# Attention blocks of 128 rows with a turned value product, in a fused attention, expert and max-of-three kernel

## Chip, cores and metric

One core of a Trainium2 chip. The time is device microseconds (us) of one launch, the median of several runs. TensorE (PE) multiplies, VectorE (DVE), ScalarE (ACT) and GpSimd (POOL) work on elements, SyncE (SP) issues most DMAs. Each engine works through its own instructions in order and waits on semaphores.

## The reference

Three stages, one after the other, in fp32:

```python
# attention: q, k, v are (4, 8, 576, 64), f is (4, 8, 576)
scores = q @ k.T / sqrt(64)
cum = cumsum(log(clip(f, 1e-4, 1)))            # along the 576 positions
scores = where(causal, -1e9, scores + cum[:, None] - cum[None, :])
attn = exp(scores - max); attn = attn / (sum(attn) + 1e-9)
x = (attn @ v)                                  # (2304 tokens, 512)
# experts: the one of 8 with the largest normalised logit, gated
logits = x/|x| @ (emb/|emb|).T / tau
x = gate * (relu(x @ w1[e]) @ w2[e])
# output
h = max(x @ W1, x @ W2, x @ W3); out = h @ Wout
```

## The kernel before, in words

The kernel has four blocks of engine programs: attention, routing, experts, output. The change is in the first two.

**Attention** (lines 156 to 723). 32 heads of 576 positions run one after the other; even and odd heads use two halves (p = 0, 1) of most buffers. A head is cut into six row blocks u of 96 queries. For each block:
- PE multiplies queries by keys (scores, L631 and L632: q and k are split into a high and a low fp32r part, stacked on 128 partitions), for the keys up to the diagonal.
- POOL makes the decay: cumrow, the running sum along the keys broadcast to 96 partitions, minus the query's own value (L343), and sets what lies above the diagonal of the last 96 columns to 1e9 by a select (L348).
- DVE adds scores and decay and takes the row minimum in one instruction (row_min, L411; everything has its sign turned), ACT takes the exponential and sums the rows (exponentials, L540).
- PE transposes the probabilities, 96 x 96 each, in batches of up to three into psT (L651); DVE (L461) and ACT (L570) copy the nine batches of a head to pT.

For every three row blocks there is a value product (value_product, L668): the 96 x 64 blocks of v are the weights, up to 288 columns of pT stream through, and the result is the output with 64 channels on partitions. ACT copies it (o_copy, L530), and PE turns it back (out_transposes, L678) with a weight of the output and a moving matrix that holds an identity and the eight normalised expert embeddings of that head, so that 64 outputs and 8 logits come out for each row. DVE adds 1e-9 to the row sums, inverts them (L418, L424) and scales both (L431, L435).

What sets the order: each engine's head() lists its steps u. PE runs scores three blocks ahead of the transposes, DVE the row minima two blocks ahead, ACT the exponentials one block ahead. The splits of the next head's q (ACT split_q L522, DVE q_low L393) and k (DVE k_high L388, POOL split_k L325) are put between them. POOL makes the decays of the head itself, four slots ahead at most. SP's step(k) (L280) loads q and k for head k+1, waits until the decays of head k-2 are made and loads cumrow for head k, waits for the last value product of head k-2 and loads v for head k:

```python
next_qk(k + 1, 1 - p)
sp.wait_ge(decay_ready, k * NB - NB)
load_cumrow(sp, k, p)
sp.wait_ge(pv_done, k * 2 - 2)
load_v(sp, k, p)
```

After every eighth head SP stores 576 rows of x (L254). At the start the logarithm of f (ACT L584) and the running sum (DVE L481) go through DRAM to become cumrow; the embeddings are normalised and transposed.

**Routing** (L771 to L964) works on 24 columns of 96 tokens: largest logit, one-hot, counts, each token's place among tiles of 128 by expert, the inverse table (L905, L910, L961), and the gate. Places and gates are written to DRAM one word a token (L836, L839), one DMA each; the output stage reads them. **Experts** and **output** are unchanged but for the count of those stores.

Of the kernel before, what the change touches and what calls it, by code (L numbers as in the profile page):

```python
# [20 lines left out]
F32 = mybir.dt.float32  # L21
F32R = mybir.dt.float32r
I32 = mybir.dt.int32
# [8 lines left out]
RB = 96  # L32
CH = 3
CW = CH * RB
# [14 lines left out]
def build(nc, qk, v, f, emb, tau, w1, w2, wf, out):  # L49
    d = Plan()  # L50
    d.qk, d.v, d.f, d.emb, d.tau, d.w1, d.w2, d.wf, d.out = qk, v, f, emb, tau, w1, w2, wf, out
# [3 lines left out]
    d.NB = d.S // RB  # L55
    d.NC = d.NH // d.HB * d.NB
    d.N = d.NC * RB
# [17 lines left out]
    with ExitStack() as top:  # L75
# [23 lines left out]
        d.pos_blocks = keep("pos_blocks", [RB, d.NC], U32)  # L99
        d.gate_blocks = keep("gate_blocks", [RB, d.NC])  # L100
# [12 lines left out]
        with ExitStack() as weights:  # L113
            with ExitStack() as route:
# [4 lines left out]
                d.parts = shared("logit_parts", [RB, d.NC, d.HB, d.E])  # L119
                d.logits = shared("logits", [RB, d.NC, d.E])  # L120
                d.top = shared("top", [RB, d.NC])
                d.rank = shared("rank", [RB, d.NC, d.E])
                d.first = shared("first", [RB, d.NC])

                d.onehot = shared("onehot", [RB, d.NC, d.E], BF16)
                d.ones = shared("ones", [RB, RB], BF16)
                d.before = shared("before", [RB, RB], BF16)
                d.tile_no = shared("tile_no", [1, d.NT, d.E])
                d.row_no = shared("row_no", [RB, P])
                d.all_tiles = shared("all_tiles", [RB, d.NT])  # L130
                d.token_no = shared("token_no", [RB, d.NC, 2])
                d.weight = shared("weight", [RB, d.E])
                d.ssq = shared("ssq", [RB, d.NC])
                with ExitStack() as ctx:
                    d.xall = ctx.enter_context(nc.sbuf_tensor("xall", [RB, d.NC, d.DM], F32))
                    attention(nc, d, sem)
# [19 lines left out]
def attention(nc, d, sem):  # L156
    NB, NH, D, S, E, DM = d.NB, d.NH, d.D, d.S, d.E, d.DM


    BATCHES = [(u, j, min(CH, u + 1 - j)) for u in range(NB) for j in range(0, u + 1, CH)]  # L160
    TB = len(BATCHES)
    TA, TV = TB // 2, TB - TB // 2
    assert TB % 2 == 1 and NB == 2 * CH

    def batches_through(u):
        return sum(1 for b in BATCHES if b[0] <= u)

    def opens_chunk(tb):

        return tb < 2 or BATCHES[tb][0] // CH != BATCHES[tb - 2][0] // CH  # L170
# [4 lines left out]
    ident_ready = sem("ident_ready")  # L175
    cum_ready, cum_stored, ncum_ready = sem("cum_ready"), sem("cum_stored"), sem("ncum_ready")
    zeros_ready = sem("zeros_ready")
    log_done, clip_done = sem("log_done"), sem("clip_done")
    square_done, norm_done, emb_scaled = sem("emb_square_done"), sem("emb_norm_done"), sem("emb_scaled")
    embT_done = sem("embT_done")  # L180
    cumT_done = sem("cumT_done")
    qk_loaded = [sem(f"qk_loaded{i}") for i in range(2)]
    v_loaded = [sem(f"v_loaded{i}") for i in range(2)]
    cumrow_loaded = [sem(f"cumrow_loaded{i}") for i in range(2)]
    cumcol_ready, decay_raw, decay_ready = sem("cumcol_ready"), sem("decay_raw"), sem("decay_ready")
# [3 lines left out]
    pv_done, o_copied, oT_done, x_done = sem("pv_done"), sem("o_copied"), sem("oT_done"), sem("x_done")  # L189
    const_ready = sem("const_ready")  # L190
    squared, weight_ready, route_chain = sem("squared"), sem("weight_ready"), sem("route_chain")
    enT_ready, r1 = sem("enT_ready"), sem("rowsum_chain")

    with ExitStack() as ctx:
# [7 lines left out]
        v_sb = sb("v_sb", [RB, 2, NB, D])  # L202
        cumrow = sb("cumrow", [RB, 2, S])
        cumcol = sb("cumcol", [RB, 2, NB])
        decay = sb("decay", [RB, 4, S])
        qs = sb("qs", [P, 2, S], F32R)
        kh = sb("kh", [P, 2, S], F32R)
        kl = sb("kl", [P, 2, S], F32R)
        negs = sb("negs", [RB, 3, S])
        rowmin = sb("rowmin", [RB, 3])  # L210
        prob = sb("prob", [RB, 3, S])
        rowsum = sb("rowsum", [RB, 2, NB])
        rsum = sb("rsum", [RB, 2, NB])
        pT = [sb("pT0", [RB, CH, CW]), sb("pT1", [RB, NB, CW])]
        o_sb = sb("o_sb", [D, CW])
# [3 lines left out]


        turn_en = sb("turn_en", [D, d.HB, D + E])
        ncum = sb("ncum", [RB, NB, NH])
# [3 lines left out]
        junk = sb("square_junk", [RB, DM])  # L226
# [5 lines left out]
        psO = ps("psO", [P, 512])  # L232
        psX = ps("psX", [P, 512])

        def decay_slot(p, u):
            return (NB * p + u) % 4

        def halves(x):
            return x.rearrange("p (b n) -> p b n", b=2)

# [6 lines left out]
        def load_v(eng, k, p):  # L247
            eng.dma_start(v_sb[:, p, :, :],
                          d.v[ds(k, 1), :, :].rearrange("a p (n c) -> (a p) n c", c=D)).then_inc(v_loaded[p], 16)

        def load_cumrow(eng, k, p):
            eng.dma_start(cumrow[:, p, :], d.cum_dram[ds(k, 1), :].to_broadcast([RB, S])).then_inc(cumrow_loaded[p], 16)

        def store_x(eng, b):  # L254
            eng.dma_start(d.x_dram[ds(b * S, S), :].rearrange("(n p) m -> p n m", p=RB),
                          d.xall[:, ds(b * NB, NB), :]).then_inc(d.x_stored, 16)

        with nc.Block() as block:
            @block.sync
            def _(sp):  # L260
                sp.dma_start(logf[:, :], d.f).then_inc(f_loaded, 16)
                load_qk(sp, 0, 0)
                load_qk(sp, 1, 1)
# [16 lines left out]
                def step(k, p, last=False):  # L280
                    if not last:
                        next_qk(k + 1, 1 - p)

# [1261 lines left out]
```

## Time and profile before

| | us |
|---|---|
| median of 3 runs | 1033.94 (1029.02 to 1035.24) |
| profiled execution: span | 1033.5 (the profile lists nothing around it) |
| attention, first exponential to last scaled output | 13.45 to 347.15 |
| routing, until the first gathered rows are asked for | 353.4 to 371.9 |
| experts | to about 705 |
| output | 713 to 1033.5 |

How to read it: busy times are sums over one engine; matmuls are pipelined and their ends modelled, so the pace of TensorE is read from one start to the next. "PEld" is the load of TensorE's weights. "SPq" rows are DMA issues. Idle time stands before an instruction with the engine and line that ended it.

### The profile page before, as it was taken

To read this page: it belongs to the slowest core of one execution; us is meant where nothing else is said; L and a number is where in the kernel's file an instruction comes from. 1 tells how busy PE (TensorE), PEld (TensorE's weight loads), DVE (VectorE), ACT (ScalarE), POOL (GpSimd) and SP (SyncE) were. 2 spreads that over 40 slices of the span, in tenths; PEclk is the share of its full clock that TensorE was granted. 3 is DMA by queue.
4 is the path that set the end of the run, shared out by engine and by line. 5 is a ranking of instruction groups with operands and counts; after the bars stand their busy time and mean duration, and the time that the engine had idled before them with its cause. 6 is when DMAs were issued, how large, how long until landed. Compare 5 with 4: busy or idle time off the path is not lost. (4 is left out here: it accounts for less than half of the span.)

```text
span 1033.5 us, 20379 instructions
## 1 busy us (share of the span) xinstructions
PE 960.5 (93%) x5312; PEld 791.9 (77%) x5313; DVE 512.4 (50%) x1183; ACT 435.9 (42%) x1040; POOL 407.4 (39%) x609
## 2 busy tenths in 40 slices
PE   5999999999999338999999999994999999999998
PEld 4676677677677227888888888873999999999996
DVE  4677687778677668834748850000432121212121
ACT  4566677677667603433333333342332221212111
POOL 5576666666667234645546553324010100000000
PEclk8899999899999768999999999996999999999999
DMA  5343634543634248635536651103320100000000
GB/s 135 76 112 80 144 86 108 120 110 84 149 80 132 78 56 248 223 106 162 189 113 209 208 184 41 41 31 104 120 72 21 41 22 12 21 21 11 21 11 31
DMA packets 44241, 98.43 MB, mean 95 GB/s; under 512 B 13992, under 2 KB 17064, under 8 KB 44208
## 3 DMA queue, kind: packets, MB, share of 16 engines
q1 hardware_dynamic: 37168, 80.17, 28.2%
q0 software_dynamic: 3440, 11.27, 3.6%
q10 hardware_dynamic: 3600, 6.56, 1.6%
q8 instruction: 20, 0.33, 0.1%
q14 instruction: 13, 0.11, 0.0%
HBM read 81.90 MB, written 16.08 MB: 95 GB/s over the span
## 5 line engine op out<-in xcount | busy, mean ns | idle before, releaser
L668 PE MATMUL psO<-pT,v_sb 96*64 96x288 f32 (+2 forms) x576 | 129.5, 372 | 0.6 <-ACT pT L570 0.6
L343 POOL TENSOR_SCALAR decay<-cumrow,cumcol 96x96 f32<-96x96 f32 (+2 forms) x192 | 118.9, 619 | 25.0 <-DMA cumrow<-cum_dram 13.4
L540 ACT ACTIVATE prob<-negs,rowmin 96x96 f32<-96x96 f32 (+2 forms) x192 | 109.4, 570 | 38.7 <-DVE rowmin L411 36.9
L1106 POOL TENSOR_TENSOR m_h_low<-hT,m_h_high 128x512 fp32r<-128x512 f32 x50 | 79.2, 1606 | 103.4 <-ACT hT L1154 103.4
L668 PEld LDWEIGHTS psO<-pT,v_sb 96*64 96x64 f32 x576 | 76.6, 142 | 50.3 <-issue 7.9
L411 DVE CUSTOM_DVE_ANT_0 negs<-psS,decay 96x96 f32<-96x96 f32 (+2 forms) x192 | 96.3, 502 | 32.6 <-POOL decay L348 19.4
L651 PE MATMUL psT<-ident,prob 96*96 96x96 f32 x672 | 94.3, 257 | 6.1 <-DVE pT L461 5.4
L762 DVE TENSOR_TENSOR wexp_low<-raw,wexp_high 128x1024 fp32r<-128x1024 f32 x62 | 98.8, 1596 | 2.1
L1456 PE MATMUL o_psU<-x_high,wb_high 128*128 128x384 f32 x288 | 97.5, 339 | 0.0
L1458 PE MATMUL o_psU<-x_high,wb_low 128*128 128x384 f32 x288 | 96.3, 334 | 0.0
L1457 PE MATMUL o_psU<-x_low,wb_high 128*128 128x384 f32 x288 | 96.2, 334 | 0.0
L1058 DVE CAST wexp_high<-raw 128x1024 fp32r<-128x1024 f32 x60 | 57.6, 960 | 74.0 <-PE m_psY L1206 63.6
L631 PE MATMUL psS<-kh,qs 128*96 128x288 f32 (+3 forms) x224 | 84.5, 382 | 6.2 <-DVE qs L393 3.4
L651 PEld LDWEIGHTS psT<-ident,prob 96*96 96x96 f32 x672 | 66.3, 129 | 27.2 <-issue 8.8
L1206 PE MATMUL m_psH<-wexp_high,m_x_high 128*128 x200 | 83.3, 416 | 0.9 <-DVE wexp_low L762 0.9
L1206 PE MATMUL m_psY<-wexp_high,m_h_high 128*128 x200 | 81.2, 406 | 1.3 <-ACT m_h_high L1153 1.2
L1206 PE MATMUL m_psH<-wexp_low,m_x_high 128*128 x200 | 80.7, 403 | 0.0
L1206 PE MATMUL m_psY<-wexp_low,m_h_high 128*128 x200 | 79.2, 396 | 0.0
L461 DVE COPY pT<-psT 96x288 f32<-96x288 f32 (+2 forms) x160 | 55.4, 347 | 45.3 <-PE psT L651 45.2
L1394 ACT ACTIVATE h_high<-max_so_far 128x384 fp32r<-128x384 f32 x36 | 18.9, 524 | 132.5 <-DVE max_so_far L1425 132.5
L632 PE MATMUL psS<-kl,qs 128*96 128x288 f32 (+3 forms) x224 | 71.3, 322 | 0.0
L325 POOL TENSOR_TENSOR kl<-qk_raw,kh 128x576 fp32r<-128x576 f32 x32 | 45.5, 1423 | 53.9 <-DVE kh L388 51.0
(166 smaller groups left out, 1969.9 us busy)
## 6 DMA issues: line engine op xcount, KB each, us to landing
raw<-in_w SPq DMA_DIRECT2D x64, 512.0 KB, 4.6
qk_raw<-in_qk SPq DMA_DIRECT2D x64, 288.0 KB, 4.5
cumrow<-cum_dram SPq DMA_DIRECT2D x32, 216.0 KB, 4.1
ys_dram<-y ACTq DMA_DIRECT2D x25, 256.0 KB, 2.0
v_sb<-in_v SPq DMA_DIRECT2D x32, 144.0 KB, 2.1
x_dram<-xall SPq DMA_DIRECT2D x4, 1152.0 KB, 6.8
raw<-in_wf SPq DMA_DIRECT2D x6, 768.0 KB, 4.5
out_rows_dram<-out_rows SPq DMA_DIRECT2D x18, 256.0 KB, 2.0
```

The costliest lines, as they stand in the source:

```text
L343: nc.gpsimd.tensor_scalar(decay[:, slot, 0:n], cumrow[:, p, 0:n], 1.0, cumcol[:, p, u:u + 1], ALU.mult, ALU.add).then_inc(decay_raw, 1)
L411: nc.vector.tensor_tensor_reduce(out=o, in0=a, in1=b, scale=1.0, scalar=BIG, op0=ALU.add, op1=ALU.min, accum_out=rowmin[:, s:s + 1]).then_ ...
L540: nc.scalar.activation(prob[:, u % 3, 0:n], negs[:, u % 3, 0:n], ACT.Exp, bias=rowmin[:, u % 3:u % 3 + 1], scale=-1.0, accum_out=rowsum[:, ...
L631: nc.tensor.matmul(o, q, kh[:, p, at:at + w], start=True, stop=False)
L651: last = nc.tensor.transpose(psT[0:RB, (p + tb) % 2, jj * RB:(jj + 1) * RB], prob[:, u % 3, (j + jj) * RB:(j + jj + 1) * RB], d.ident[0:RB ...
L668: last = nc.tensor.matmul(psO[0:D, at:CW], v_sb[:, p, j, :], pT[c][:, j, at:CW], start=(j == 0), stop=(j == nj - 1))
L762: eng.tensor_tensor(low, d.raw[:, q, :], high.bitcast(F32), ALU.subtract).then_inc(d.pieces_split, 1)
L1106: nc.gpsimd.tensor_tensor(hl[:, half, :], hT[:, half, :], hh[:, half, :].bitcast(F32), ALU.subtract).then_inc(h_lo, 1)
L1206: return nc.tensor.matmul(out, rows[:, c, :], cols, start=start, stop=stop)
L1456: nc.tensor.matmul(out, ah, bh, start=(c == 0), stop=False)
L1457: nc.tensor.matmul(out, ah, bl, start=False, stop=False)
L1458: last = nc.tensor.matmul(out, al, bh, start=False, stop=(c == len(pairs) - 1))
```

## The change

Row blocks have 128 queries, four of them and a tail of 64. Probability blocks become the weights and v the moving matrix of the value product, which then gives rows of queries directly; v has nine columns more: eight with v times the embeddings (made on PE for two heads at a time from a transposed v, value_logits, copied by DVE and POOL) and one of ones, which gives the row sum. The output copy, the turn through the identity and the row sums of the exponential go. The query's own decay is dropped, as it moves a whole row and falls out of the softmax; POOL makes the decay of a block with one select on cumrow, for the head after the one the others work on. SP loads q and k two heads ahead, and cumrow one. Decay, scores with decay, probabilities and their transposes have a buffer for each block. x and the tables of the routing have five columns a batch, the fifth half full, and stores are split for it.

```diff
@@ build, buffers @@
-    d.NB = d.S // RB
+    d.NB = -(-d.S // P)
...
-        v_sb = sb("v_sb", [RB, 2, NB, D])
...
+        v_sb = sb("v_sb", [P, 2, NB, W])
+        vT_sb = sb("vT_sb", [P, NB * P])
+        ven = sb("ven", [P, NB, 2, E])
...
@@ loads and stores @@
         def load_v(eng, k, p):
...
+            whole = P * (NB - 1) * D
+            eng.dma_start(v_sb[:, p, 0:NB - 1, 0:D],
+                          d.v[ds(k, 1), 0:whole].rearrange("a (p n c) -> (a p) n c", p=P, c=D)).then_inc(v_loaded[p], 16)
+            eng.dma_start(v_sb[0:TAIL, p, NB - 1, 0:D],
+                          d.v[ds(k, 1), whole:whole + TAIL * D].rearrange("a (p c) -> (a p) c", c=D)
+                          ).then_inc(v_loaded[p], 16)
+
+        def load_vT(eng, i):
+            eng.dma_start(vT_sb[:, 0:S], d.vT[ds(i, 1), :, :].rearrange("a p s -> (a p) s")).then_inc(vT_loaded, 16)
...
@@ SP @@
+                def step(k, p, count, ahead=True):
+
+                    if p == 0:
+                        sp.wait_ge(ven_done, count)
+                        load_vT(sp, count)
+                    sp.wait_ge(pv_done, NB * (k - 1))
+                    load_v(sp, k, p)
+                    if ahead:
+                        next_qk(k + 2, p)
+
+                    sp.wait_ge(decay_ready, NB * (k - 1))
                     load_cumrow(sp, k, p)
...
@@ POOL @@
+                def mask(k, p, u):
...
+                    nc.gpsimd.affine_select(out=decay[u][:, :], in_=cumrow[0:rows_of[u], p, 0:keys_of[u]],
+                                            compare_op=ALU.is_ge, fill=masked, base=u * P,
+                                            pattern=[[-1, keys_of[u]]], channel_multiplier=1).then_inc(decay_ready, 1)
...
+                def head(k, p, count, prepare=True):
+
+                    pool.wait_ge(cumrow_loaded[1 - p], 16 * (count + p))
                     for u in range(NB):
...
+                        mask(k + 1, 1 - p, u)
+                        if u == 1:
+                            ven_copy(k + 1, 1 - p, count + p)
+                        if u == 2 and prepare:
+                            split_k(k + 2, p)
...
@@ DVE @@
+                def finish(k, p):
+
+                    dve.wait_ge(pv_done, NB * (k + 1))
+                    nc.vector.tensor_scalar(rsum[:, p, :], out_blocks(p)[:, :, W - 1], 1e-9, None, ALU.add
+                                            ).then_inc(sums, 1)
...
+                def head(k, p, count, first=False, last=False, prepare=True):
                     for u in range(NB):
...
                         if u + 2 < NB:
                             row_min(k, p, u + 2)
                         elif not last:
                             row_min(k + 1, 1 - p, u + 2 - NB)
...
+                        if u in by_dve:
+                            copy(k, p, u)
+                        if u == 0 and p == 1 and not last:
+                            keep_ven(count)
+                        if u == 1 and not first:
+                            finish(k - 1, 1 - p)
+                        if u == 2 and prepare:
+                            k_high(k + 2, p, count + 1)
+                        if u == 3 and prepare:
+                            q_low(k + 2, p)
...
@@ ACT @@
                         if u + 1 < NB:
                             exponentials(k, p, u + 1)
                         elif not last:
                             exponentials(k + 1, 1 - p, 0)
...
+                        if u in by_act:
+                            copy(k, p, u)
...
+                        if u == 2 and prepare:
+                            split_q(k + 2, p, count + 1)
...
+                split_q(0, 0, 1)
                 act.wait_ge(clip_done, 1)
                 nc.scalar.activation(logf[:, :], logf[:, :], ACT.Ln).then_inc(log_done, 1)
-                split_q(0, 0, 1)
...
@@ PE @@
+                def value_product(k, p, u, count):
+
+                    m = rows_of[u]
+                    copies_done(k, u)
...
+                    for j in range(u + 1):
+                        n = rows_of[j]
+                        last = nc.tensor.matmul(psO[0:m, p, u * W:(u + 1) * W], pT[u][0:n, j * m:(j + 1) * m],
+                                                v_sb[0:n, p, j, :], start=(j == 0), stop=(j == u))
                     last.then_inc(pv_done, 1)
...
+                def value_logits(i):
...
+                    for j in range(NB):
+                        at = ven_at + j * 2 * E
+                        last = nc.tensor.matmul(psT[:, 1, at:at + 2 * E], vT_sb[:, j * P:(j + 1) * P],
+                                                en_pairs[:, ds(i % (HB // 2), 1), :].rearrange("p a e -> p (a e)"),
                                                 start=True, stop=True)
...
+                        transposes(k, p, u, count if p == 1 and not last else None)
+                        if u > 0:
+                            value_product(k, p, u - 1, count)
+                        elif not first:
+                            value_product(k - 1, 1 - p, NB - 1, count - (1 - p))
...
@@ routing, SP @@
-                    sp.dma_start(d.pos_dram.rearrange("(n p) -> p n", p=RB), pos_u[:, :].bitcast(I32)
-                                 ).then_inc(d.pos_stored, 16)
+                    for to, of in token_runs(d, d.pos_dram, pos_u):
+                        sp.dma_start(to, of.bitcast(I32)).then_inc(d.pos_stored, 16)
...
+def token_runs(d, flat, blocks):
+
+    by_batch = flat.rearrange("(b t) -> b t", t=d.S)
+    blocks = blocks[:, :].rearrange("p (b n) -> p b n", n=d.NB)
+    whole = P * (d.NB - 1)
+    return [(by_batch[:, whole:d.S].rearrange("b p -> p b"), blocks[0:TAIL, :, d.NB - 1])] + [
+        (by_batch[:, i * P:(i + 1) * P].rearrange("b p -> p b"), blocks[:, :, i]) for i in range(d.NB - 1)]
```

Here D is 64, E is 8, W is 73, TAIL is 64; by_act is (1, 3, 4), by_dve (0, 2); turned[u] is the width of a block's transposes.

## Rows read from the trace of the kernel before

**Rows 1.** The page, busy us, share of the span and instructions.

```profile
PE 960.5 (93%) x5312; PEld 791.9 (77%) x5313; DVE 512.4 (50%) x1183; ACT 435.9 (42%) x1040; POOL 407.4 (39%) x609
```

**Rows 2.** Stretches: length, busy us and instructions by engine, PEclk, DMA share, GB/s.

```profile
13.00:55.00 42.00, 39.49 (x217) 28.57 (x218) 26.23 (x96) 23.16 (x70) 27.33 (x55) 0.84 0.35 86
55.00:97.00 42.00, 41.82 (x285) 30.25 (x284) 32.39 (x120) 27.98 (x83) 29.79 (x63) 1.00 0.42 107
...
719.00:1033.50 314.50, 309.39 (x1680) 294.90 (x1680) 79.64 (x129) 69.92 (x125) 10.11 (x11) 0.99 0.11 36
```

**Rows 3.** Waits, 55 to 307 us: waiting, releaser: us in total, times, longest.

```profile
POOL decay L343 <- DMA cumrow<-cum_dram: 11.1, 3, 3.7
...
PE psT L651 <- DVE pT L461: 5.4, 3, 1.8
```

**Rows 4.** PE in order of time, one head: start, us, line.

```profile
129.92 0.40 PE L631 MATMUL psS<-kh,qs 128*96 128x384 f32 x1
...
131.25 2.65 PE L668 MATMUL psO<-pT,v_sb 96*64 96x288 f32 x12
133.82 0.37 PE L631 MATMUL psS<-kh,qs 128*96 128x288 f32 x1
...
135.00 0.72 PE L678 MATMUL psX<-turn_en,o_sb 64*96 x6
135.66 0.54 PE L651 MATMUL psT<-ident,prob 96*96 96x96 f32 x4
136.12 1.19 PE L668 MATMUL psO<-pT,v_sb 96*64 96x288 f32 x6
...
139.47 0.39 PE L631 MATMUL psS<-kh,qs 128*96 128x384 f32 x1
```

**Rows 5.** Chain that ended last, output stage: start, us.

```profile
747.23 0.44 PE o_psX L1449 x4
```

**Rows 6.** SP's DMA issues of one head; then, of cumrow's tile, issue to landing.

```profile
134.06 0.32 SPq L248 DMA_DIRECT2D v_sb<-in_v  x1
134.63 1.12 SPq L244 DMA_DIRECT2D qk_raw<-in_qk  x2
136.03 0.34 SPq L252 DMA_DIRECT2D cumrow<-cum_dram  x1
...
DMA to landing us min/median/max: 2.7/4.1/7.1
```

**Rows 7.** Instructions by shape, 0 to 520 us: busy us, mean ns, idle before.

```profile
L348 POOL TENSOR_SCALAR_AFFINE_SELECT decay<-decay 96x96 f32<-96x96 f32 x192 | 51.3, 267 | 32.5 <-POOL decay L343 31.8 <-DVE rowmin L411 0.7
L393 DVE SCALAR_TENSOR_TENSOR qs<-qk_raw,qs 64x576 fp32r<-64x576 f32 x32 | 49.9, 1560 | 1.2 <-ACT qs L522 0.3
L325 POOL TENSOR_TENSOR kl<-qk_raw,kh 128x576 fp32r<-128x576 f32 x32 | 45.5, 1423 | 53.9 <-DVE kh L388 51.0 <-DVE rowmin L411 2.9
...
L570 ACT ACTIVATE pT<-psT 96x288 f32<-96x288 f32 x96 | 39.0, 407 | 38.9 <-PE psT L651 38.8
...
L411 DVE CUSTOM_DVE_ANT_0 negs<-psS,decay 96x96 f32<-96x96 f32 x32 | 8.1, 253 | 16.0 <-POOL decay L348 13.3 <-ACT prob L540 2.5 <-issue 0.2
```

**Rows 8.** The start in order of time.

```profile
3.23 0.68 ACT L584 ACTIVATE logf<-logf 32x576 f32<-32x576 f32 x1 [1.05 <-DVE logf L478]
...
6.60 0.68 ACT L522 ACTIVATE qs<-qk_raw 128x576 fp32r<-128x576 f32 x1 [2.69 <-DMA qk_raw<-in_qk]
...
13.45 0.37 ACT L540 ACTIVATE prob<-negs,rowmin 96x96 f32<-96x96 f32 x1 [0.93 <-DVE rowmin L411]
```

**Rows 9.** End of the attention and routing, in order of time.

```profile
346.98 0.17 DVE L435 TENSOR_TENSOR logit_parts<-psX,rsum 96x24 f32<-96x24 f32 x1
...
364.69 5.57 DVE L910 TENSOR_TENSOR row_hot<-row_of,row_no 96x768 bf16<-96x768 f32 x4
```

**Rows 10.** A wait of PE, in order of time; then the stretch after it.

```profile
199.92 0.45 PE L651 MATMUL psT<-ident,prob 96*96 96x96 f32 x3 [1.83 <-DVE pT L461]
...
201.00:206.00 5.00, 5.00 (x14) 2.40 (x13) 4.19 (x11) 2.24 (x8) 4.12 (x6) 0.53 0.00 1
```

More of the change, by code:

```diff
@@ L31 @@
 P = 128
-RB = 96
-CH = 3
-CW = CH * RB
+TAIL = 64
 G = 3
@@ L156, in attention @@
 def attention(nc, d, sem):
[L157 to L170, printed above, removed]
+    NB, NH, D, S, E, DM, HB = d.NB, d.NH, d.D, d.S, d.E, d.DM, d.HB
+    W = D + E + 1
+    by_act = (1, 3, 4)
+    by_dve = (0, 2)
+    assert NB == 5 and S == 4 * P + TAIL and HB % 2 == 0
+    rows_of = [min(P, S - u * P) for u in range(NB)]
+    keys_of = [min((u + 1) * P, S) for u in range(NB)]
+    turned = [(u + 1) * rows_of[u] for u in range(NB)]
     s_scan = sem("a_chain")
@@ L355, in _ @@
+                split_k(0, 0)
+                split_k(1, 1)
+                pool.wait_ge(cumrow_loaded[0], 16)
+                for u in range(NB):
+                    mask(0, 0, u)
+                ven_copy(0, 0, 1)
                 head(0, 0, 1)
@@ L553, in square, with head @@
                                          accum_out=d.ssq[:, ds(n, 1)]).then_inc(squared, 1)
-                def head(k, p, count, first=False, last=False, squares=None):
+                def head(k, p, count, last=False, squares=None, prepare=True):
                     for u in range(NB):
@@ new lines, in scores, with transposes @@
+                    for bank, low, w in parts:
+                        o = psS[:, at + bank, 0:w]
+                        nc.tensor.matmul(o, q, kh[:, p, low:low + w], start=True, stop=False)
+                        last = nc.tensor.matmul(o, q, kl[:, p, low:low + w], start=False, stop=True)
+                    last.then_inc(scores_done, 1)
+                def transposes(k, p, u, pair=None):
+                    m = rows_of[u]
+                    if u >= 2:
+                        copies_done(k, u - 2)
+                    elif not (isinstance(k, int) and k == 0):
+                        copies_done(k - 1, u + NB - 2)
+                    if u == 2 and pair is not None:
+                        pe.wait_ge(ven_kept, pair + 1)
+                    if u == 0 and pair is not None:
+                        value_logits(pair)
+                    pe.wait_ge(exp_done, NB * k + u + 1)
+                    hold(pe, pe_passed)
+                    for j in range(u + 1):
+                        last = nc.tensor.transpose(psT[:, (p + u) % 2, j * m:(j + 1) * m],
+                                                   prob[u][:, j * P:(j + 1) * P], d.ident[0:m, 0:m])
+                    last.then_inc(pT_done, 1)
```

519 lines of the change are left out of this document (211 added, 308 removed).

## The prediction

> **What bounds the kernel now.** I read the page's busy shares first, then the stretches, the waits of the attention, one head in order of time, and the DMA queue. TensorE is busy 93% of the span [rows 1]. By stretches its share is 94 and 99.6% in the attention (13 to 344 us, two stretches shown) and 98% in the output stage, and but for the first stretch the granted clock is near full there; the change leaves the expert and output products as they are, so only the first 372 us can move [rows 2]. Within the attention almost nothing delays TensorE: the one wait of size comes three times, 5.4 us in all, and goes back to a decay row that arrives late (POOL waits 11.1 us for cumrow, also three times) [rows 3]. One head at full clock takes 9.55 us from the product over 384 keys to the same product of the next head, 129.92 to 139.47 [rows 4]. So the attention is bound by TensorE's instruction stream, plus disturbances: its 32 heads last from the first exponential at 13.45 to the last scaled output at 347.15, 333.7 us or 10.4 a head [rows 8, 9].
>
> **The change, TensorE.** A head now has two value products (2.57, from 131.25 to 133.82, and 1.19) and two turns of the output through the identity (0.66 each, 135.00 to 135.66): 5.08 us; scores and transposes fill the other 4.47 [rows 4]. The value product turned round has 15 matmuls, two instructions each, with 73 moving columns and a weight block of probabilities. Not the columns but the weight load sets its pace: four fp32 transposes of 128 columns take 0.44, so 0.11 a load [rows 5]. Ten blocks of 128 make 20 loads, 2.2; the five of the 64-row tail I take at half, 10 x 0.06 = 0.6; starts of five groups 0.3 (an estimate from the 0.07 by which the 2.57 and 1.19 exceed a smooth stream): 3.1. The turns go; the logit product of values and embeddings is 10 loads a pair, 0.55 a head with nothing else. Scores lose 512 of 4480 streamed columns and a pair of matmuls, 0.3; transposes stay (15 x 0.11 against 21, four of which take 0.46). Sum: 4.2 + 3.1 + 0.55 = 7.85 a head against 9.55. Bounds for the turned product: 2.4 if loads hide half, 4.3 if each costs its full 0.14; neither decides, because of what follows.
>
> **DVE, ACT, POOL.** DVE is busy 32.4 of 42 us, ACT 28.0, POOL 29.8 [rows 2]. Copies of the output, four of nine copies of transposes and half the sums leave; the exponentials lose their row sums; POOL's add and its copy of columns leave, and its select grows from 96 columns (0.27, [rows 7]) to 128 to 576. No row has a select that wide. Between nothing per column and the rate of the POOL subtraction beside it (1.42 us for 576, [rows 7]) the five cost 1.4 to 4.6 us a head; I take 2.5, near the add of the same sizes that it replaces. All three engines end below 7 us a head, and hide unless a wait orders them.
>
> **The wait that does.** Before, the row cumrow of head k+1 was issued behind the load of v for head k. Now SP's step for head k is: wait for the last value product of head k-2, two loads of v, two loads of q and k for head k+2, then cumrow of head k. POOL selects head k while the others work on head k-1, and DVE takes the first row minimum of head k in step 3 of 5 of head k-1. The last product of head k-2 is in step 0 of the same head k-1. So the load has about half a head, where it had one and a half. The ring, from one end of a last value product (V4) to the next:
> - V4 to SP's first load 0.16 (133.90 to 134.06); two loads of v at 0.57, 1.14; from the qk issue to the cumrow issue 1.40 [rows 4, 6]: 2.7.
> - cumrow's landing: median 4.1, from 2.7 to 7.1 [rows 6], behind the same two qk loads; it is 288 KB now instead of 216, so 4.4 as an estimate.
> - POOL wakes 0.1, selects 128 columns 0.28, hands over 0.15; DVE's minimum 0.33; ACT's exponential 0.3 until its next start [rows 7, 8]: 1.16.
> - ACT's copy for V4 stands behind that exponential in ACT's order: 0.43 for 320 columns (0.41 for 288, [rows 7]) and 0.06 to TensorE; V4 itself 0.65 plus 0.25 until its end shows: 1.4.
> Sum 9.7 us, above TensorE's 7.85. TensorE then waits some 2 us a head: about 0.8 before block 0, 0.4 before V4, 0.4 before the 576-key product (behind DVE's split of q, 1.56, [rows 7]), and small ones. In every second head the logit product stands in this gap, nearly fills it and adds 0.2, so 9.8 on average. That is no better than 9.55: what the matmuls save turns into a wait for the DMA. Bounds from the landing: 3.5 gives 8.9, 5.0 gives 10.4.
>
> **What else moves.** The three cumrow stalls at the stores of x: the store is issued behind the cumrow of its step, so it mostly lies in slack; I charge 1.5 each, 4.5, where before each cost a stall and a slow stretch. Start: ACT splits q of head 0 before the logarithm, so the logarithm comes at about 7.3 instead of 3.23 [rows 8], and the chain logarithm, running sum, store, row load follows: 4.0 later. The first exponential is at 17.5. With 5 us for the first heads at half clock (it cost about as much before, in the stretch 13 to 55 with 0.84, [rows 2]): 17.5 + 31 x 9.8 + 5 + 4.5 = 330.8 for the first exponential of the last head; from there 7.9 to its last transpose, 1.85 for two value products, 1.15 for the finish: 341.7 against 347.15. The tail is shorter inside these (no copy, no turn). Routing has 20 columns instead of 24, about a sixth of its wide DVE instructions (5.57 for row_hot, [rows 9]): 1.3 saved; the split store of x costs 0.4. The ten position stores instead of two, some 4.5 us of issue on SP, lie beside DVE's chain, whose loads wait for later anyway; uncovered, they would cost up to 3. Net -6.4: span 1033.5 to 1027.1. The profiled execution is its span (nothing is listed around it), 0.4 us below the median of 1033.94, so I forecast 1027.
>
> **Rivals.**
> 1. The clock falls (the other side). Before, a wait of 1.83 us on TensorE was followed by a drop from 2.4 to 1.2 GHz: clock 0.53 in 201 to 206, though the engine was busy then [rows 10]. Waits of 0.3 inside a head never did it. The new idle pieces, 0.8, 0.4 and 0.4 close together, lie between. Those 5 us at 0.53 lost 2.35 us of TensorE's work; about 0.7 of such a loss finds slack in the head that follows, so a drop costs 1.7. One drop a pair: 16 x 1.7 = 27, so 1054; it decides as soon as every second pair or more drops (13, then slower than before). For it: three waits, three drops. Against it: shorter pieces. The Trainium skill, TensorE: Matmul & The Clock Gate, "A second HAM failure mode: psum-queue depth-cycling", says that short idling between groups of matmuls, if frequent, already makes the clock swing between its two levels; by that rule this rival holds. No row here shows a drop from waits below a microsecond, so the trace has not confirmed it.
> 2. The row comes in time: if cumrow lands in 2.7, its shortest, the ring is 8.0 and TensorE's 7.85 binds: 1027 - 31 x 1.7 = 974. For it: the queue is empty when SP issues. Against it: some 1010 KB of loads in a burst (144 of v, 576, 288), and the median with the same loads ahead is 4.1.
> 3. POOL's wide select runs at the upper bound, or v in pieces of 256 bytes (rows of 64 floats in a 73-wide tile, 576 of them instead of 96) delays what is queued behind it: 0.8 to 1 us more in the ring, 31 x 0.9 = 28, so 1055.
> 4. The change saves nothing on TensorE (loads at 0.14): 9.1 instead of 7.85, still below the ring: same time as my forecast, so it has no chance of its own.
>
> **How the numbers follow.** My forecast 0.45, between 1010 and 1044 by the landing (0.5 us a head is 16); clock 0.26; row in time 0.17; slow select or v 0.12. One per cent, about what a measurement of this kernel tells from no change, is 10: below 1023.6 lie 0.18 of the forecast and all of rival 2; within lie 0.27 of the forecast, 0.05 of the clock rival and 0.02 of rival 3; above, 0.31. Faster 0.35, same 0.34, slower 0.31. The range for 8 in 10 runs from the middle of rival 2 to a little above rivals 1 and 3, 992 to 1062; the forecast's own is 1010 to 1044.
>
> **What would show it.** Right: POOL's select of block 0 waits for DMA cumrow in nearly every head; DVE's first row minimum then waits for POOL; TensorE's share in the attention falls to about 80%; a head takes 9.6 to 10; turned products pace at 0.11 for 128 rows. Wrong: no wait of POOL for cumrow and a head of 8 us (rival 2); a granted clock below 0.95 in the middle of the attention (rival 1); selects of 576 columns above 1 us, or cumrow landing above 5 (rival 3).

## The result, and the profile after

The changed kernel takes 1070.6 us, median of four runs (1067.6 to 1072.3), against 1032.8 for the kernel before in its own four: a ratio of 1.036, 95% interval 1.033 to 1.039. It is slower, and 43.6 us above the forecast of 1027. The profiled execution has a span of 1068.1.

First the page: busy shares [rows 1], and the granted clock in 40 slices.

```profile
PE 937.3 (88%) x5202; PEld 818.0 (77%) x5203; DVE 451.9 (42%) x917; ACT 380.9 (36%) x719; POOL 327.3 (31%) x386
...
PEclk9888798779889956999999999998899999999999
```

TensorE has less to do and is still busy 937 us, because part of it ran at the lower clock: the same 5202 instructions take 884 us in a version below that holds the full clock through most of the attention. The stretches answer to [rows 2]: span and length, busy time of each engine with its instructions, granted clock, DMA share.

```profile
13.00:55.00 42.00, 37.03 (x230) 32.55 (x231) 23.06 (x73) 16.80 (x34) 17.45 (x28) 0.88 0.46 117
55.00:97.00 42.00, 35.98 (x242) 30.97 (x241) 21.48 (x72) 17.71 (x34) 17.33 (x28) 0.86 0.41 109
181.00:223.00 42.00, 34.40 (x206) 29.71 (x205) 18.28 (x59) 16.15 (x34) 14.06 (x25) 0.76 0.43 122
```

Where the stretch from 55 us had TensorE 99.6% busy at full clock, it is now 86% busy at 0.86, and 82% at 0.76 in a later one: idle and slow at once. The waits in the attention, 55 to 349 us [rows 3], say for what (engine, tile, line, releaser: total, times, longest):

```profile
POOL decay L342 <- DMA cumrow<-cum_dram: 184.1, 26, 11.5
ACT prob L539 <- DVE rowmin L428: 114.8, 68, 4.0
...
PE psT L650 <- ACT prob L539: 19.5, 13, 2.1
...
PE psT L676 <- DMA vT_sb<-in_vT: 14.8, 11, 3.7
...
PE psO L666 <- DVE pT L452: 10.4, 15, 1.2
```

POOL waits for cumrow in every head, 7.1 us on average. TensorE's own list shows two ends of this, block 0's probabilities and DVE's copy of a block's transposes, and a load that the forecast's list of SP's step leaves out, the transposed v. One turn of the ring in order of time (start, duration, engine, line; the idle time before it stands in brackets):

```profile
164.74 0.59 SPq L242 DMA_DIRECT2D v_sb<-in_v  x1
165.51 0.49 SPq L244 DMA_DIRECT2D v_sb<-in_v  x1
166.33 1.12 SPq L237 DMA_DIRECT2D qk_raw<-in_qk  x2
167.63 0.44 SPq L252 DMA_DIRECT2D cumrow<-cum_dram  x1
172.14 0.64 POOL L342 TENSOR_SCALAR_AFFINE_SELECT decay<-cumrow 128x128 f32<-128x128 f32 x2 [6.75 <-DMA cumrow<-cum_dram]
172.62 0.29 DVE L428 CUSTOM_DVE_ANT_0 negs<-psS,decay 128x128 f32<-128x128 f32 x1 [4.03 <-issue]
172.95 0.40 ACT L539 ACTIVATE prob<-negs,rowmin 128x128 f32<-128x128 f32 x1 [3.08 <-DVE rowmin L428]
173.26 0.42 ACT L547 ACTIVATE pT<-psT 128x320 f32<-128x320 f32 x1
173.50 0.30 PE L650 MATMUL psT<-ident,prob 128*128 128x128 f32 x1 [1.59 <-ACT prob L539]
173.82 1.62 PE L666 MATMUL psO<-v_sb,pT 128*64 128x73 f32 x10
175.62 0.59 SPq L242 DMA_DIRECT2D v_sb<-in_v  x1
```

Read it downward: the lines follow one from another (the next two loads behind the first, the row behind them, then POOL, DVE, ACT and TensorE), and the last is the first of the next turn, 10.88 us later. Its terms: v loads 1.59, qk to cumrow 1.30, landing and wake 4.51, select to the copy's start 1.12, copy to V4 0.56, V4 to SP 1.80. That is the ring of the forecast, in its order (V4 is its name for a head's last value product).

The v loads mark a turn, so their spacing counts the heads: 25 heads without a store of x, and without the first and the last, take 10.1 to 12.7, 10.85 on average. The three with a store take 15.5 to 16.0; one of them on SP:

```profile
290.14 0.59 SPq L242 DMA_DIRECT2D v_sb<-in_v  x1
...
293.95 0.42 SPq L256 DMA_DIRECT2D x_dram<-xall  x1
294.72 0.57 SPq L258 DMA_DIRECT2D x_dram<-xall  x1
295.91 1.21 SPq L249 DMA_DIRECT2D vT_sb<-in_vT  x1
305.63 0.62 SPq L242 DMA_DIRECT2D v_sb<-in_v  x1
```

The transposed v goes out behind the store, at 295.91, and TensorE starts on it at 301.24 after 3.11 us of waiting, at half clock. V4 shows the clock at this point of the ring, 0.96 to 0.99 at full and up to 1.67 at half; a value between says that the clock changed meanwhile:

```profile
152.23 0.96 PE L666 MATMUL psO<-v_sb,pT 128*64 128x73 f32 x10
163.21 1.34 PE L666 MATMUL psO<-v_sb,pT 128*64 128x73 f32 x10
...
186.33 1.67 PE L666 MATMUL psO<-v_sb,pT 128*64 128x73 f32 x10
```

What the new instructions cost (by line and form in 55 to 349 us: count, busy, mean ns, idle before):

```profile
L666 PE MATMUL psO<-v_sb,pT 128*128 128x73 f32 x517 | 81.8, 293 | 10.4 <-DVE pT L452 10.4
...
L342 POOL TENSOR_SCALAR_AFFINE_SELECT decay<-cumrow 64x576 f32<-64x576 f32 x26 | 17.2, 663 | 0.0
L342 POOL TENSOR_SCALAR_AFFINE_SELECT decay<-cumrow 128x512 f32<-128x512 f32 x26 | 15.9, 612 | 0.0
...
L342 POOL TENSOR_SCALAR_AFFINE_SELECT decay<-cumrow 128x128 f32<-128x128 f32 x26 | 7.6, 292 | 184.1 <-DMA cumrow<-cum_dram 184.1
```

The select, for which [rows 7] had nothing wider than 96 columns, takes 0.29 for 128 and 0.66 for 576; the five of a head take the 2.5 us that were forecast. The mean of 293 ns for a matmul is its time in a pipeline; the pace, from start to start, is read below where the clock is full.

Outside the attention two things moved. The first exponential starts at 19.19 instead of 13.45 [rows 8]. From the last scaled output of x to the end pass 695.3 us (372.81 to 1068.1) against 686.4 before, although the routing up to the first gather of rows is 2.8 shorter (22.1 against 24.85).

### The profile page after: what moved, and what is told of

Read it like the earlier page. It is cut to its first block and busy times, and to the rows that moved or that the text cites. A ratio compares the mean times of both kernels' runs of the same rounds, so it can differ in the third digit from the quotient of the medians.

```text
span 1068.1 us, 18289 instructions
## 1 busy us (share of the span) xinstructions
PE 937.3 (88%) x5202; PEld 818.0 (77%) x5203; DVE 451.9 (42%) x917; ACT 380.9 (36%) x719; POOL 327.3 (31%) x386
## 5 line engine op out<-in xcount | busy, mean ns | idle before, releaser
L666 PE MATMUL psO<-v_sb,pT 128*128 128x73 f32 (+2 forms) x960 | 138.7, 283 | 10.9 <-DVE pT L452 10.4
L539 ACT ACTIVATE prob<-negs,rowmin 128x128 f32<-128x128 f32 (+4 forms) x160 | 94.9, 601 | 135.9 <-DVE rowmin L428 135.1
L666 PEld LDWEIGHTS psO<-v_sb,pT 128*128 128x128 f32 (+2 forms) x960 | 121.7, 194 | 26.3 <-issue 18.8
L428 DVE CUSTOM_DVE_ANT_0 negs<-psS,decay 128x128 f32<-128x128 f32 (+4 forms) x160 | 84.5, 542 | 134.1 <-issue 115.1
L342 POOL TENSOR_SCALAR_AFFINE_SELECT decay<-cumrow 128x128 f32<-128x128 f32 (+4 forms) x160 | 76.9, 500 | 210.0 <-DMA cumrow<-cum_dram 209.8
L650 PE MATMUL psT<-ident,prob 128*128 128x128 f32 (+1 forms) x480 | 86.8, 295 | 28.1 <-ACT prob L539 22.6
L632 PE MATMUL psS<-kh,qs 128*128 128x256 f32 (+2 forms) x192 | 86.1, 450 | 13.1 <-POOL kl L334 13.1
L650 PEld LDWEIGHTS psT<-ident,prob 128*128 128x128 f32 (+1 forms) x480 | 61.2, 160 | 45.5 <-issue 44.9
L633 PE MATMUL psS<-kl,qs 128*128 128x256 f32 (+2 forms) x192 | 69.5, 364 | 0.0
L547 ACT ACTIVATE pT<-psT 128x256 f32<-128x256 f32 (+2 forms) x96 | 44.2, 461 | 54.3 <-PE psT L650 53.6
```

Of the source, the lines that this page charges most:

```text
L342: nc.gpsimd.affine_select(out=decay[u][:, :], in_=cumrow[0:rows_of[u], p, 0:keys_of[u]], compare_op=ALU.is_ge, fill=masked, base=u * P, pa ...
L428: nc.vector.tensor_tensor_reduce(out=o, in0=a, in1=b, scale=1.0, scalar=BIG, op0=ALU.add, op1=ALU.min, accum_out=rowmin[u][:, :]).then_inc ...
L539: nc.scalar.activation(prob[u][:, 0:keys_of[u]], negs[u][:, :], ACT.Exp, bias=rowmin[u][:, :], scale=-1.0).then_inc(exp_done, 1)
L632: nc.tensor.matmul(o, q, kh[:, p, low:low + w], start=True, stop=False)
L650: last = nc.tensor.transpose(psT[:, (p + u) % 2, j * m:(j + 1) * m], prob[u][:, j * P:(j + 1) * P], d.ident[0:m, 0:m])
L666: last = nc.tensor.matmul(psO[0:m, p, u * W:(u + 1) * W], pT[u][0:n, j * m:(j + 1) * m], v_sb[0:n, p, j, :], start=(j == 0), stop=(j == u))
```

## The experiments

The theory (A in the texts below): SP's order closes the ring, and the lower clock is what its idle pieces add. The rival (B in the first of them): the new matmuls, bound by weight loads, lower the clock by themselves.

**The order undone, on the new matmuls.** Cumrow becomes the first thing in SP's step:

```diff
 def step(k, p, count, ahead=True):
+    sp.wait_ge(decay_ready, NB * (k - 1))
+    load_cumrow(sp, k, p)
     if p == 0:
         sp.wait_ge(ven_done, count)
         load_vT(sp, count)
...
-    sp.wait_ge(decay_ready, NB * (k - 1))
-    load_cumrow(sp, k, p)
```

> SP loads cumrow of head k as the first thing of its step, ahead of the wait for the last value product of head k-2, and nothing else is changed. Theory A (the ring through SP and the DMA makes the head 11.0 us): POOL's waits for cumrow, 210 us in the attention, go to under 15; TensorE sets the pace, but the transposed v stands behind the same wait and is now itself issued too late, so TensorE waits some 2 us in every second head: a head of 9.0 on average, 1068 - 31 x 2.0 = about 1006. Theory B (the granted clock makes it, because the turned value product leaves TensorE too little to do; the wait for cumrow is only filled time): POOL's wait goes, but TensorE stays busy and at half clock for two to four us a head: a head of 10.5 or more, over 1050.

Measured 1051.2 in one run, 45 above Theory A and just inside the range of B: only 19 us less than the changed kernel. The wait for cumrow shrank to 32.8 us between 55 and 300, and another took its place:

```profile
PE psT L675 <- DMA vT_sb<-in_vT: 34.5, 11, 6.3
```

SP issues this load behind the cumrow of its step, about 4 us behind the end of V4. The 2 us a pair of the expectation were about right (2.0 and 2.5 in two pairs read), but the clock fell behind them (0.76 to 0.88 in all six stretches of 42 us from 55 us on), and the stores of x, ahead of it in the queue, made 16 to 16.8 of three heads. So the second load is moved too, from the even step into the odd step of the head before (and one ahead of the loop):

```diff
-    if p == 0:
-        sp.wait_ge(ven_done, count)
-        load_vT(sp, count)
+    if p == 1 and ahead:
+        sp.wait_ge(ven_done, count + 1)
+        load_vT(sp, count + 1)
```

> As the kernel with cumrow first, and the load of the transposed v is moved a head earlier, into the odd step, so that it no longer stands right before its use. Theory A (ring): no wait of POOL or TensorE for a DMA is left in the attention, a head takes TensorE's own 7.9 to 8.3 us, granted clock above 0.97 from 55 us on, 1068 - 31 x 2.9 = about 978, from 970 to 990. Theory B (clock): the half clock stays where value logits and the tail's product stand next to each other, a head takes 9.5 or more, over 1020.

Measured 978.4 (977.5 to 979.3), 0.945 of the kernel before (0.943 to 0.947). Two of its stretches:

```profile
55.00:97.00 42.00, 40.86 (x330) 35.80 (x330) 34.49 (x98) 24.81 (x51) 22.60 (x36) 1.00 0.65 175
...
139.00:181.00 42.00, 39.36 (x323) 34.55 (x322) 32.20 (x94) 26.55 (x56) 22.55 (x35) 1.00 0.62 170
```

Same matmuls, full clock, 330 instructions where the changed kernel got through 242. A pair of heads takes 15.75 us (from the transposes of block 0, 59.43, to the same two heads on, 75.18), 7.9 a head. The eight matmul instructions of block 3's product take 0.92 from their start to the next, 0.11 each:

```profile
65.29 1.11 PE L667 MATMUL psO<-v_sb,pT 128*128 128x73 f32 x8
66.21 0.48 PE L633 MATMUL psS<-kh,qs 128*128 128x512 f32 x1
```

POOL still waits for cumrow here, 33.7 us between 55 and 265, where the expectation had none; but nothing waits for POOL (DVE 0.3 in all). Rival B falls: these matmuls hold the clock when nothing keeps them waiting.

**The other half alone.** Only the transposed v is moved, cumrow stays last:

> Only the load of the transposed v is moved a head earlier; cumrow stays behind v and qk. Theory A (the row's ring sets the head; the wait for the transposed v, 14.8 us in 11 odd heads, lies beside it): 1055 to 1070, POOL's waits for cumrow still some 200 us in the attention. Theory C (the transposed v is the ring that counts, as it alone took 73 us off between the two kernels with cumrow first): below 1010.

Measured 1047.7 in one run, 7 below the range. Most heads still take 10.2 to 11, but the three with a store fall from 15.5 to 16.0 to 10.5 to 10.8. That is where the store had cost: SP waits for the finished rows, issues two stores of 1.15 MB together, and the transposed v stood behind them. The logit product, too, no longer lengthens a head: at full clock both kinds of head take 10.2 to 10.6. The two loads are two rings beside each other; moved singly they save 19 and 23 us, together 92.

**The order alone, on the old matmuls.** In the kernel before, SP's step is put in the order of the change:

```diff
-    if not last:
-        next_qk(k + 1, 1 - p)
-    sp.wait_ge(decay_ready, k * NB - NB)
-    load_cumrow(sp, k, p)
     sp.wait_ge(pv_done, k * 2 - 2)
     load_v(sp, k, p)
+    if not last:
+        next_qk(k + 1, 1 - p)
+    sp.wait_ge(decay_ready, k * NB - NB)
+    load_cumrow(sp, k, p)
```

> The kernel before with only the order of SP's step changed to that of the change: wait for the last value product of head k-2, load v, load q and k, then load cumrow. All matmuls, decays and copies stay those of the kernel before. Theory A (the order alone closes a ring): cumrow of a head is issued some 6 us into the head before, lands 4.1 later, at the end of that head, where POOL needed it 3 to 4 us earlier: a wait for cumrow in nearly every head, a head of 11.5 to 13 instead of 9.55 to 10.4, 1090 to 1110. Theory B (the new matmuls lower the clock, the order does not matter): 1030 to 1040 as before.

Measured 1186.4 in one run. SP shows the turn, 15.4 us a head:

```profile
157.28 0.33 SPq L248 DMA_DIRECT2D v_sb<-in_v  x1
157.86 1.14 SPq L244 DMA_DIRECT2D qk_raw<-in_qk  x2
159.28 0.34 SPq L252 DMA_DIRECT2D cumrow<-cum_dram  x1
172.68 0.32 SPq L248 DMA_DIRECT2D v_sb<-in_v  x1
```

Not one matmul is new, and the clock is 0.67 to 0.83 in the ten stretches of 42 us from 55 us on. The direction was right, the size far off: here POOL makes a head's decays only in that head, so almost the whole head stands in the ring. The order that suits the new POOL schedule badly suits the old one worse.

**One term of the ring.** Five blocks of v in one DMA of 160 KB instead of two:

> The changed kernel with v in one DMA of five blocks (the last padded on the host to 128 rows) instead of two; the order of SP's step stays. Theory A: one issue of 0.8 leaves the ring, 11.0 becomes 10.2: 1070 - 31 x 0.8 = about 1045. If SP's issue time is hidden beside something: 1065 to 1072.

Measured 1051.1 in one run, 19.5 less where 25 were expected. The issue of v fell by 0.67 (1.59 to 0.92), not 0.8, and the row landed some 0.2 later. Heads without a store take 9.6 to 10.6 with two exceptions, against 10.1 to 12.7; of those at full clock, the heads without a logit product take 9.8 on average against 10.3, those with one 10.4 against 10.9, so 0.5 is off each. Two stretches ran wholly at full clock, with the ring in place:

```profile
55.00:97.00 42.00, 34.12 (x260) 28.30 (x258) 22.93 (x75) 18.99 (x36) 17.95 (x31) 1.00 0.44 116
139.00:181.00 42.00, 34.11 (x259) 27.86 (x257) 22.83 (x74) 21.73 (x45) 17.38 (x28) 1.00 0.48 121
```

TensorE is 81% busy there, at a head of some 10.1: the ring without the clock. SP's issue time was in it.

**The clock as a term.** Dummy transposes on TensorE where it waits for block 0:

```diff
+    if u == 0 and not (isinstance(k, int) and k == 0):
+        for _ in range(5 if p else 12):
+            nc.tensor.transpose(psO[:, 1 - p, 384:512], d.ident[:, :], d.ident[:, :])
```

> The changed kernel with its ring left as it is, and dummy transposes of the identity put on TensorE where it waits for the first probabilities of a head: 12 in even heads (1.3 us at full clock), 5 in odd ones (0.5), into columns of psO that nothing reads. They leave the result as it is. Theory A with the clock as a term of the ring: the granted clock stays at 1.0 in most heads, the last value product takes 0.9 instead of 1.6, and the head falls from 11.0 to 10.2: 1068 - 31 x 0.75 = about 1045, with POOL's wait for cumrow still there. If the clock has no part in the ring: 1065 to 1072. If the clock were everything: below 1000.

Measured 1082.0 in one run, above all three ranges. Two stretches of the same kernel:

```profile
165.00:207.00 42.00, 35.99 (x278) 30.64 (x278) 20.91 (x70) 20.47 (x42) 15.28 (x27) 0.99 0.46 123
223.00:265.00 42.00, 38.70 (x231) 33.85 (x232) 21.09 (x69) 17.66 (x37) 16.22 (x25) 0.74 0.33 88
```

In the first the clock held, and three heads took 10.2, 10.8 and 10.3 with the ring in place: what the changed kernel's own heads take where V4 runs at full clock. In the second it had fallen at 229 us behind another wait, 1.20 for DVE's copy of block 2. From there to V4 at 238.07 TensorE works at half clock without a pause, the five transposes of the filler in 1.06 instead of 0.54: now TensorE itself is the longer path, and such heads take 13.6 to 15.2. As a total the run decides nothing; it gave the head at full clock, and a second gap.

**The row one step earlier, and that second gap.** With the transposed v early, cumrow is put between v and qk:

> The transposed v a head earlier, and cumrow issued behind the loads of v but ahead of those of q and k. Theory A: the ring loses the 1.30 from the qk issue to the cumrow issue, and the row no longer lands behind 576 KB, 3.0 instead of 4.4 as an estimate; with V4 at full clock 0.7 less again: 10.9 - 1.3 - 1.4 - 0.7 = 7.5 to 8.3, at or just above TensorE's 7.9: 980 to 995. If the landing does not depend on what is ahead of it: a head of 8.9 to 9.6, 1010 to 1030.

Measured 1046.6 in one run, no better than with cumrow last (1047.7). Cumrow's median landing was 4.0, not 3.0: with the 576 KB of qk behind it instead of ahead it gains 0.4. The ring is shorter, 8.4 to 9.4 in every second head, but the heads between took 10.2 to 14.4, at a clock of 0.74 to 0.88. TensorE's largest wait, 55 to 300 us:

```profile
PE psO L667 <- DVE pT L453: 14.9, 13, 1.3
```

That is DVE's copy of block 2, which the changed kernel waits for as well (10.4 us in 15 waits). DVE has that copy behind its row minima of blocks 3 and 4. Before the minimum of block 3 it waits 1.06 for POOL's select of that block, which stands behind k's split of 1.93 (read at 126 us); the minimum of block 4 then follows late without a wait of its own. The late row has a second way to TensorE. The copy is put ahead of the minimum:

```diff
 for u in range(NB):
+    if u == 2:
+        copy(k, p, u)
     if u + 2 < NB:
         row_min(k, p, u + 2)
...
-    if u in by_dve:
+    if u == 0:
         copy(k, p, u)
```

> The kernel with cumrow behind v (1046.6) with one more edit: DVE copies the transposes of block 2 ahead of its row minimum of block 4 instead of behind it. There TensorE waits 1.0 to 1.2 us for that copy in about every second head (14.9 us in 13 waits between 55 and 300), and the clock falls behind it. Theory A (the late row delays block 4 through POOL's queue, DVE holds the copy behind that minimum, and the gap brings the half clock): the wait for the copy goes, the granted clock in the attention rises from 0.86 to above 0.95, 31 x 1.2 less or more: 990 to 1012. Theory B (the landing of cumrow still sets the head): 1035 to 1047.

Measured 1010.6 in one run: 36 us from the order of two instructions. The stretch from 55 us, first of the kernel with the row after v, then with the copy moved:

```profile
55.00:97.00 42.00, 36.57 (x246) 31.08 (x244) 22.76 (x73) 17.89 (x35) 17.36 (x28) 0.87 0.45 110
```

```profile
55.00:97.00 42.00, 37.11 (x282) 30.98 (x282) 26.11 (x87) 22.08 (x43) 20.63 (x32) 1.00 0.50 126
```

TensorE's busy time is nearly the same; the clock is not, and 15% more gets done. How much of the 36 us is the wait itself and how much the clock, the two runs don't separate.

**A version that beats both.** In the 978.4 kernel one gap was left, 0.53 before the transposes of block 3, in the heads in which ACT squares finished rows:

```diff
-    if u == 1 and squares is not None:
+    if u == NB - 1 and squares is not None:
         square_of(squares)
...
-split_q(0, 0, 1)
 act.wait_ge(clip_done, 1)
 nc.scalar.activation(logf[:, :], logf[:, :], ACT.Ln).then_inc(log_done, 1)
+split_q(0, 0, 1)
```

> Cumrow first and the transposed v a head earlier (978.4 measured), and two edits on ACT: the logarithm ahead of the first split of q, and the square of a finished row block moved from behind the copy of block 1 to the end of a head. The trace of the kernel with cumrow first shows one gap left on TensorE, 0.53 before the transposes of block 3, 20 times from 97 us on and not in the eight heads that have no squares: 24 x 0.53 = 12.7. The start: first logarithm at 8.5 there, it should come at about 3.5, 4 to 5 us. Together 978.4 - 17 = about 961. If the gap belongs to something other than the square: 973.

Measured 963.5 (962.7 to 964.9), 0.933 of the kernel before (0.930 to 0.936). The first exponential comes at 15.24.

**What follows the attention.** In this kernel, too, the first product of the experts is late: rows are gathered from 289.73, and TensorE's first transposes of them start at 305.52. In the changed kernel it is 394.89 and 407.94 (13.05 us); before, 371.91 and 377.17 (5.26). Here the gather of the changed kernel and TensorE's first use of it, each from its engine's timeline:

```profile
394.89 1.16 POOL L717 DMA_INDIRECT rows<-x_dram,token_now  x1 [0.29 <-POOL token_now L857]
```

```profile
407.94 1.09 PE L1198 MATMUL m_psX<-ident,rows 128*128 128x128 f32 x4 [14.19 <-PEq L828]
```

In between, ten stores of positions and gates, one word a token, are under way, where there were two. They are moved behind the last expert's loads:

> The best kernel so far (963.5) with the ten stores of positions and gates moved from the routing into the experts, behind the last expert's loads on SP, and the loads that read them back moved behind them. Theory A (the ten word-wise stores hold up the first gather of rows: 289.73 to the first product at 305.52 there, 15.8 us, against 5.3 in the kernel before with two stores): the first product comes 5 to 6 us after the gather, 963.5 - 10 = 953, from 950 to 956. Theory B (the gather is late for another reason, the split store of x or the rows themselves): 961 to 965.

Measured 958.1 (956.3 to 960.5), 0.927 (0.924 to 0.929). The cause was right:

```profile
289.02 1.16 POOL L718 DMA_INDIRECT rows<-x_dram,token_now  x1 [0.29 <-POOL token_now L851]
```

```profile
294.13 1.09 PE L1198 MATMUL m_psX<-ident,rows 128*128 128x128 f32 x4 [6.26 <-PEq L829]
```

The gather takes 5.1 us instead of 15.8; but the time stayed above the expected 950 to 956, as the tiles from 514 on lost 8 again, where another gather met the moved stores. The kernel before with the same move:

> The kernel before with its two stores of positions and gates moved in the same way. Theory A (it is the ten stores instead of two, not their place alone): here the gather already lands 5.3 us after its issue, against a median of 4.2 for all 22 gathers, so 1 us or nothing is to be had: 1028 to 1036. If the two stores cost as much as the ten: below 1026.

Measured 1034.2 in one run, beside 1034.3 unmoved: moving its two stores gained nothing. Last, the ten stores wait until all rows are in:

> As the kernel with late stores (958.1), but SP issues the ten stores of positions and gates, and the loads that read them back, only when the last gather of rows has landed. In 958.1 the first product came 10.7 us sooner after its gather and the third tile was 14.3 ahead of the kernel without the edit, and then the gather beside the ten stores landed 15 us after its issue (517.5 to 532.5) and the tiles lost 5.3 and 2.8 us. Theory A (ten word-wise stores hold up any gather that they meet): no tile is late now, 963.5 - 14 = 949, or 0.922 of the kernel before, if stores (15) and loads (9) are through when the first rows of y are gathered, some 30 us after the last gather of rows; up to 6 more if not. Theory B (the two late tiles had another cause): 956 to 960.

Measured 957.6 (957.1 to 957.7), 0.927 (0.924 to 0.929): 9 above the expectation and the same as the 958.1 kernel, so within the range of Theory B. B's reason doesn't hold, though: all 25 tiles started on time, the last 15.7 ahead of the 963.5 kernel; then the stores met the last two stores of y, for which ACT waits:

```profile
ACT m_h_high L1155 <- DMA ys_dram<-y: 12.9, 2, 8.7
```

So each transfer seen to meet these stores paid some 7 to 11 us for them. A place that hides them was not found; fewer, longer pieces were not tried.

## Why the prediction was wrong, point by point

**Right.** The wait, its place and its way round: POOL for cumrow in every head, through DVE, ACT, V4 and SP. TensorE's own head, forecast at 7.85, is 7.9 once the ring is open (the 9.55 beside it in the forecast is the shorter of two kinds of head; the other took 9.96 to 10.07 before); the turned product paces at 0.11 for 128 rows; the five selects cost 2.5 us (0.29 to 0.66); cumrow lands in 4.4. Rival 3's select part falls with these, rival 2 too, and the changed kernel does save the matmul time it claims (rival 4).

**Wrong: the step that sums the ring.** It made a head 9.8; the trace has 10.6 where V4 runs at full clock. Three loads of v show its two kinds, 10.22 for a head without a logit product and 11.05 for one with it (V4 0.96 and 0.99):

```profile
74.28 0.59 SPq L242 DMA_DIRECT2D v_sb<-in_v  x1
84.50 0.59 SPq L242 DMA_DIRECT2D v_sb<-in_v  x1
95.55 0.59 SPq L242 DMA_DIRECT2D v_sb<-in_v  x1
```

- "Two loads of v at 0.57, 1.14" measured 1.59: the first takes 0.59 to issue, the second follows 0.77 behind its start, and the qk load 0.82 behind that. The other terms came within about 0.1 at full clock, so the ten such heads without a logit product take 10.3 on average where 9.7 was summed. Rival 3 had the pieces of v in the ring at 0.8 to 1; half of that came, as issue time. The run with one load bears out that the term is real.
- "In every second head the logit product stands in this gap, nearly fills it and adds 0.2": it adds 0.6 (six such heads, 10.9 on average). It waits for the transposed v, which SP issues behind cumrow; with that load early the 0.6 is gone.
- "V4 itself 0.65 plus 0.25" holds at full clock, where V4's start to SP's first load is 1.13 to 1.19; in nine of the 25 heads without a store V4 ran wholly or partly at half clock. They took 7 us more in all than the others; the forecast had charged 5 for half clock, at the start.

**Wrong in part: the clock as a rival beside the forecast.** It was given 0.26, as a case of its own at 1054. The idle that makes it came from the very ring that was forecast, so the likeliest case already contained it, and the rival's sign, a granted clock below 0.95, came together with the forecast's. "Waits of 0.3 inside a head never did it" left open what 0.8 does; the wait before block 0 measured 1.6. But its price was 7 us, and a part of what the stores cost, rather than 27: at half clock TensorE is slower everywhere, and in this kernel that lengthens a head only where V4 or the logit product is on the ring. The Trainium skill, TensorE: Matmul & The Clock Gate, "A second HAM failure mode: psum-queue depth-cycling", says of one kernel that frequent short idling swings the clock between its two levels. The trace agrees in part: it fell in the changed kernel, yet the run with one load of v held 1.00 from 55 to 97 us with 7.3 us of waits, the longest 1.2.

**Wrong: the step that charged a store 1.5.** Each of three heads with a store took 15.5 to 16.0 beside 10.9, 4.6 to 5.1 more: 14.7 in all for 4.5. "The store is issued behind the cumrow of its step, so it mostly lies in slack" overlooked the load of the transposed v, which is behind the store. The step of SP was listed without this load; it alone is worth 23 us. Part of these 5 us is the half clock that follows the wait.

**Wrong: the ten stores "lie beside DVE's chain; uncovered, they would cost up to 3".** They were priced as issue time on SP. They cost the gather 7.8 (13.05 against 5.26).

The sum, from the profiled execution: the 28 turns between the loads of v at 29.85 and 348.49 took 318.6; at 9.8 each, with the 5 and the 4.5, they would have taken 283.9. Of these 34.7 the ring at full clock makes 22.6 (0.8 a turn), the stores 10.2, the clock 2. The attention's first and last turns came 5.3 shorter than forecast, so from first exponential to last scaled output it took 353.6 where 324.2 was forecast, 29.4 more. The start gave 1.7 (the logarithm came at 8.48, not 7.3, as ACT loads a table for 1.28 ahead of it), and what follows the attention 9.8 (695.3 where 685.5 was forecast): 1027.1 + 40.9 = 1068.0. The median lies 2.5 above that execution.

## What to carry to other kernels

When a load is moved behind a wait, list everything in that queue behind the wait, with the head and step in which each is needed, and close the ring for every one of them; here three (cumrow, the transposed v, block 3's decay by way of POOL and DVE) were each late, and opening one showed the next. A ring that comes out longer than TensorE's work brings idle time with it, so price its TensorE terms at the lower clock too, as part of the forecast, and ask whether TensorE's whole work at that clock is still shorter than the ring: with the filler it was not. A gain in matmuls shows only when the loads come in time: the same matmuls gave 1071 or 978 by the place of two loads.

## What the runs showed of the hardware that was not expected

- The row broadcast to 128 partitions (288 KB) landed in a median of 4.4 us with 720 KB of loads issued just ahead of it and of 4.0 with 144 KB ahead and 576 behind; in the kernel before, with 216 KB, in 4.1. Neither its size nor its place among the loads made the difference expected.
- Word-wise stores in ten pieces (18 KB in all) delayed the transfers seen to meet them: a gather of rows took 13.0 to 15.8 until its first use instead of 5.1 to 5.3, and ACT waited up to 8.7 for a store of y. The two stores of the same words in the kernel before cost nothing that moving them would have gained (1034.2 against 1034.3).
- How much idle lets the clock fall isn't settled: it stayed at 1.00 with TensorE not busy for 7.9 of 42 us in one kernel (one load of v, 55 to 97), and was 0.87 with 5.4 not busy in another (row after v, the same stretch).
